# Two of three stage-end barriers of a scan and two-expert-layer kernel, built without GpSimd's drain

**Profile.** How to read it: one execution, slowest core, us unless ns; L and a number is a source line. 1 busy time by engine, 2 the same in 40 slices (tenths; PEclk the granted TensorE clock), 3 DMA queues, 4 the chain that set the end, 5 groups by cost and what they waited for, 6 DMA issues and landing times. The chain is left out here.

```text
span 2418.6 us, 51799 instructions
## 1 busy us (share of the span) xinstructions
PE 2275.1 (94%) x18040; PEld 2115.4 (87%) x18041; DVE 1385.8 (57%) x3385; ACT 809.9 (33%) x2027; POOL 954.6 (39%) x1035
## 2 busy tenths in 40 slices
PE   7883699999999999999999869999999999999997
PEld 7882588888888888888898869999999999999997
DVE  8887876776767777676644443333333333333332
ACT  4440324242332423223333223333333333333332
POOL 5660133333333333333433353535353535335333
PEclk9996699999999999999999979999999999999998
DMA  7894112121211212121221131122121212111111
GB/s 271 286 318 154 53 36 71 40 68 43 71 36 40 73 39 70 44 71 36 77 75 42 45 104 46 40 82 77 43 75 47 78 44 68 53 44 42 41 45 39
DMA packets 86191, 182.95 MB, mean 76 GB/s; under 512 B 14318, under 2 KB 50929, under 8 KB 86066
## 3 DMA queue, kind: packets, MB, share of 16 engines
q0 software_dynamic: 31872, 85.58, 11.5%
q1 hardware_dynamic: 40722, 82.34, 9.9%
q10 hardware_dynamic: 13472, 13.37, 2.0%
HBM read 118.94 MB, written 64.13 MB: 76 GB/s over the span
## 5 line engine op out<-in xcount | busy, mean ns | idle before, releaser
L1891 DVE SCALAR_TENSOR_TENSOR m_hl<-m_hP,m_hh 128x256 fp32r<-128x256 f32 x664 | 275.0, 424 | 538.3 <-ACT m_hh L1851 486.4
L1851 ACT ACTIVATE m_hh<-m_hP 128x256 fp32r<-128x256 f32 x664 | 247.6, 384 | 516.9 <-PE m_hP L1804 516.2
L1111 ACT ACTIVATE m_hh<-m_hP 128x512 fp32r<-128x512 f32 (+1 forms) x320 | 189.9, 593 | 630.3 <-PE m_hP L976 624.6
L837 POOL DMA_INDIRECT y_rows<-spare,m_dest x164 | 180.9, 1103 | 537.9 <-DVE m_dest L1454 489.3
L1414 DVE SCALAR_TENSOR_TENSOR m_hl<-m_hP,m_hh 128x512 fp32r<-128x512 f32 (+1 forms) x320 | 218.6, 683 | 274.9 <-ACT m_hh L1111 253.2
L827 POOL DMA_INDIRECT spare<-h_rows,m_idx x164 | 193.9, 1182 | 57.1 <-issue 37.5
L1743 POOL DMA_INDIRECT xg<-y_rows,m_idx x168 | 166.0, 988 | 96.1 <-POOL m_idx L1739 70.5
L1754 POOL DMA_INDIRECT out_dram<-m_rows,m_dest x166 | 168.2, 1013 | 54.5 <-issue 54.5
L1739 POOL COPY m_idx<-rows_i 128x2 int32 (+1 forms) x84 | 15.5, 184 | 398.7 <-ACT m_meta L1855 380.9
L1804 PE MATMUL m_hP<-xh,w_0h 128*128 128x256 f32 x656 | 131.8, 282 | 11.2 <-issue 11.2
L1815 PE MATMUL m_yP<-w_1h,m_hh 128*128 128x256 f32 x672 | 139.2, 289 | 1.0 <-DVE m_hl L1891 1.0
(11 more groups left out here) (306 smaller groups left out, 5708.7 us busy)
## 6 DMA issues: line engine op xcount, KB each, us to landing
spare<-in_moe_w_dram SPq DMA_DIRECT2D x32, 1024.0 KB, 5.6
f_in<-in_f_logit_dram SPq DMA_DIRECT2D x39, 512.0 KB, 4.5
x_in<-in_x_dram SPq DMA_DIRECT2D x39, 512.0 KB, 5.3
h_rows<-rows ACTq DMA_DIRECT2D x25, 512.0 KB, 4.5
h_rows<-spare SPq DMA_DIRECT2D x14, 512.0 KB, 6.2
xg<-y_rows,m_idx POOLq DMA_INDIRECT x168
out_dram<-m_rows,m_dest POOLq DMA_INDIRECT x166
spare<-h_rows,m_idx POOLq DMA_INDIRECT x164
```

Of the source, the lines that this page charges most:

```text
L837: pool.indirect_dma_start(dst[:, :], bass.IndirectOffsetOnAxis(ap=dest[:, k:k + 1].bitcast(U32), axis=0), rows[(i - 1) % 2][:, k, 0:ROW].b ...
L1111: act.activation(hh[f % 2][:, tokens(i)], hP[f % 2][:, tokens(i)], ACT.Relu).then_inc(hh_ready, 1)
L1851: act.activation(hh[f % AHEAD][:], hP[f % AHEAD], ACT.Relu).then_inc(hh_ready, 1)
L1891: dve.scalar_tensor_tensor(out=hl[f % AHEAD][:], in0=hP[f % AHEAD], scalar=0.0, in1=hh[f % AHEAD][:].bitcast(F32), op0=ALU.max, op1=ALU.su ...
```

**Starting point.**

| | us |
|---|---|
| median of three runs | 2413.83 (2413.49 to 2415.52) |
| the profiled execution, its own time | 2420.34 |
| its span, from the first to the last instruction | 2418.6 |
| PE busy | 2275.1 (94%) |
| POOL busy | 954.6 (39%) |
| DVE busy | 1385.8 (57%) |
| ACT busy | 809.9 (33%) |

**Task.**

```python
# 1. gated scan over the sequence, 4 sequences of 5056 steps
h = f[:, t] * h + i[:, t] * x[:, t]
# 2. eight experts with a fixed capacity; (token, expert) pairs taken in descending order of score
h = np.maximum(x[mask] @ w1[e], 0.0)
out[mask] = h @ w2[e]
# 3. eight experts, each token to its best one, weighted by the softmax probability
expert_idx = np.argmax(logits, axis=1)
h = np.maximum(xe @ w1[e], 0.0)
ye = h @ w2[e]
out[mask] = gate_w[mask, None] * ye
```

**Patch.** The blocks of `route_and_experts` and `experts_top1` are opened with `no_gpsimd_drain=True`. The block of `scan_stage` stays as it is.

```diff
--- before.py
+++ after.py
@@ -772,7 +772,7 @@
         scatter_issued = sem("scatter_issued")
         ready = sem("ready")
         dv = sem("dv")
-        block = ctx.enter_context(nc.Block())
+        block = ctx.enter_context(nc.Block(no_gpsimd_drain=True))
 
         def piece(k, n):
 
```

**Effect.** Run time went down by 0.56%.

The changed kernel takes 2399.96 us (median of six runs, 2399.46 to 2402.82), the kernel before 2413.34 us in the same comparison. The ratio is 0.9944, with a 95% interval of 0.9933 to 0.9954: 13.5 us less, at least 11.1 and at most 16.2. The forecast was 2400.0 us in a range from 2397.5 to 2406.5.

A forecast was written before the change was run, and what follows sets the result against it. PE, busy 94% of the span, was taken to bound the kernel, with gains only where it stands still. 4.75 us (second barrier) plus 9.05 us (third) gave 13.8 us off the 2413.83 us median: 2400.0 us, range 2397.5 to 2406.5.

The forecast's parts named there:

- Where the time could be: Whole kernel: PE is busy 94% of the span, so the edit pays only where PE stands still, as at both edited barriers.
- The second barrier, 4.75 us: Barrier ending route_and_experts' predecessor stage: without GpSimd's drain VectorE is last, engines pass at 1404.45 instead of 1409.2, 4.75 us less.
- Carried by the chain: Behind the second barrier: SyncE's weight load and the chain to PE's takeover move by the full 4.75 us.
- The clock, taken as zero: PE's start behind the second barrier: clock rises as long after it as before, zero; low side -1.5 us.
- The third barrier, 9.05 us: End of the program: GpSimd's drain of 9.05 us goes, nothing else happens in it, the term is 9.05 us.
- The sum, 13.8 us: Both edited barriers: 4.75 + 9.05 = 13.8 us, taken off the median 2413.83, giving 2400.0 us.
- The fixed price: Second and third barriers: about 9 us belong to any drain on a GpSimd that has issued indirect DMAs, whatever their number.
- The fourth rival: Second stage's indirect DMAs: without the drain they go as slowly as the first stage's, up to 2447 us; chance 0.03.
- The third rival: Both edited barriers: GpSimd's next instruction, the semaphore, takes over the wait and time stays at 2413.8 us; chance 0.04.

The follow-up runs named there:

- second profile of before: The kernel before, unchanged, run once more to get another profile: 2414.32 us.

**Why the prediction was right, and which of its reasons was not.**

- **Where the time could be.** Right. Only the two barriers changed. The idle stretch between VectorE's end and SyncE's load went from 5.45 to 0.64 us (forecast: 5.4 to about 0.7).
- **The second barrier, 4.75 us.** Right: 4.8 us in the two profiles, 5.3 us (2.9 to 7.7) by itself in time. VectorE's drain is next, and the passing comes 0.2 us after its end, where 0.26 was assumed.
- **Carried by the chain.** Right: 38.88 against 38.90 us from the load to TensorE's taking over. That the second gather's later issue (1.83 us of pause instead of 0.30) cost nothing was not foreseen and is luck as far as the forecast goes.
- **The clock, taken as zero.** The term was right, its reason was not: the clock does not rise as long after TensorE's start as before. Stretches behind the barrier (columns as in the earlier trace rows), first of the changed kernel, where TensorE starts at 1404.74, then of the first kernel of the experiments (drain at the program's end only), where it starts at 1404.76:

```profile
1404.80:1407.50 2.70, 2.70 (x13) 2.70 (x14) 0.42 (x1) 0.38 (x1) 0.95 (x1) 0.50 1.01 404
1408.50:1410.00 1.50, 1.50 (x15) 1.50 (x15) 0.47 (x2) 0.39 (x1) 0.00 (x0) 1.00 1.09 356
```
```profile
1408.50:1410.00 1.50, 1.50 (x10) 1.50 (x9) 0.48 (x2) 0.39 (x1) 0.00 (x0) 0.53 1.07 351
```

  Both lack GpSimd's drain at this barrier, and yet the clock is back at the 2.4 GHz level 3.3 us after the start in one and 5.1 us in the other. In the two profiles of before it took 4.7 and 3.1 us. Read from stretches of 0.2 us, it is 3.0 to 6.1 us over all thirteen traces, with values from 3.0 to 5.5 where the drain is there and from 3.3 to 6.1 where it is not or comes early. The wait of the earlier trace rows takes this up: 1.7 us in the changed kernel, 1.0 in the other, 0.9 and 1.9 in the two profiles of before, and never under 0.4.

```profile
PE m_tP L1794 <- DMA xg<-y_rows,m_idx: 1.7, 1, 1.7
```
```profile
PE m_tP L1794 <- DMA xg<-y_rows,m_idx: 1.9, 1, 1.9
```

  Since TensorE still waited in each, the gather decides and the term is zero. The rise from 0.9 to 1.7 us between the two main profiles is therefore no effect of the change.
- **The third barrier, 9.05 us.** Right: the piece between GpSimd's last branch and the passing went from 9.3 to 0.3 us, which is 9.0. By itself in time it is 9.2 us (5.8 to 12.6), and the time stayed 1.7 to 1.8 us above the span.
- **The sum, 13.8 us, taken off the median.** Measured 13.5 (11.1 to 16.2). To carry the difference and not the level was needed: 2406.5, off the profiled time, would have been 6.5 us too high. The Trainium skill's page "Runtime: NRT & Kernel Launch", section "The ~15µs preamble/postamble breakdown", would have laid that 6.5 us to the profile's own overhead, the same for every kernel. Here it was one slower execution; the second profile of before was at 2414.32 us, within the range of the other runs, and the profiled execution of the changed kernel, 2399.87 us, was at its median too.
- **The fixed price.** Wrong, though it changed no number, because both lengths were read from the trace of the very drains that went. That both lengths looked alike was chance: I took those behind 330 and 334 indirect DMAs for a constant, and they were two like points of a sawtooth, 106 and 110 on a scale of 112. An estimate for another place by that reason would have missed: 0.4 us for a drain behind 4, 0.7 us behind 120.
- **The fourth rival, slower gathers without the drain.** Out: 987 ns on average in the changed kernel, 988 before.

```profile
L1743 POOL DMA_INDIRECT xg<-y_rows,m_idx x168 | 165.8, 987 | 101.4 <-POOL m_idx L1739 70.5
```

- **The third rival, the next instruction waits instead.** Out: the semaphore instructions of GpSimd at line 581 are 17 ns long and the barrier opens at once.
- **The 12 ns of a drain.** The Trainium skill's page "VectorE: DVE Perf Modes", section "The DRAIN you can't avoid", gives about 12 ns for the drains that the runtime puts ahead of and behind every kernel. A drain at the end of a block is the program's own, and that figure holds for none of GpSimd's here: 0.33 us at the first barrier, where nothing had been issued, 0.04 us right behind another drain, up to 9.22 us otherwise. The 0.33 us lie mostly beside GpSimd's last instruction, as its timeline before the barrier shows; only 0.07 us are behind it:

```profile
191.10 0.23 POOL L422 TENSOR_TENSOR score_s<-halves 128x16 f32<-128x16 f32 x1 [1.67 <-ACT halves L357]
```

**What to carry to other kernels.**

Where a stage ends on a barrier, look up each engine's drain in the view of the barrier's source line: the busy times do not count it. What dropping the last one to end can give is the time by which it ends behind the next. In these runs a drain on GpSimd behind indirect DMAs of 128 rows took about 0.08 us for each since the last drain, up to 9 us, and it cost time only where GpSimd was the last to arrive. If the code already waits for all its transfers, the drain can go. If it must stay, another one earlier, under a wait of GpSimd, makes the last one short. It has to stay, or give way to a wait, where GpSimd's own compute results are read behind the barrier without a semaphore; that is argued from the program and was not tried.

**What the runs showed of the hardware that I had not expected.**

A drain on GpSimd takes 0.06 us plus 0.0817 us for every indirect DMA issued since the last drain, with all transfers landed (0.39 us for 4, 7.88 us for 96, 8.89 us for 108), and the count starts anew after 112 (0.70 us for 120, 3.97 us for 160, 4.97 us for 284). Right behind another drain it takes 0.04 us. Right behind gathers, three drains for 8, 8 and 16 lasted 2.3, 2.3 and 2.5 us past the last issue; that they wait there for the gathers to land is likely but not shown, since the traces lack these landings.

The count's starting anew isn't free for the issues. No gather or scatter of the second stage gets longer (at most 1.03 us), but GpSimd stands still for about 2.2 us instead of 0.30 ahead of the 114th since the drain, and again 112 further on (2.28 and 2.27 us in the kernel before). That is some 2 us for each 112, where a drain for as many takes 9.2 us. In the whole program it comes four times before and five times in the changed kernel.
